# The first token tile split straight from PSUM, the first keys counted alone, and GpSimd for the low parts of w_out in the prologue

## The chip, the cores and the metric

The kernel runs on one core of one Trainium2 chip. The metric is the device time in microseconds (us) of one execution, the median of the runs. The engines are named as in the profile: PE is TensorE, DVE is VectorE, ACT is ScalarE, POOL is GpSimd, and SP is the engine that only issues DMAs here.

## What is computed

The reference chains three blocks: attention with pooled keys and values, a block of two matrix products with a leaky rectifier between them, and a second block with a gated product.

```python
k_p = k.reshape(B, H, Sp, pool, D).mean(axis=3)      # pool = 8, q, k, v: (8, 8, 576, 64)
v_p = v.reshape(B, H, Sp, pool, D).mean(axis=3)
scores = scale * np.matmul(q, k_p.transpose(0, 1, 3, 2))
attn = softmax(scores);  x = attn @ v_p              # then (B*S, H*D) = (4608, 512)
...
h = x @ moe_w_in                                     # (512, 2048)
x = np.maximum(0.01 * h, h) @ moe_w_out              # (2048, 512)
...
a = x @ w1;  b = x @ w2                              # (512, 1024) each
out = ((a * b) @ w3) @ w_out                         # (1024, 1024), (1024, 512)
```

All is float32. The kernel computes each matrix product with three passes of a rounded format: every operand is a high part and a low part (value minus high part), and a product is high x high + high x low + low x high. So each weight and each activation must be split in two before a matmul can use it.

## The kernel before

The work falls in three stages. The **prologue** (the first 107 us) does five pairs of heads of the attention (EARLY = 5; a pair is two heads of one batch, and the four pairs of batch 0 are the x of 576 tokens) and, between their steps, the "fold": w3 @ w_out is formed once, in 64 parts of three matmuls each, from w3 blocks that PE transposes ("turn") and from four blocks of w_out2 that are split into high and low ("split"). The **first block** goes over nine tiles of 512 tokens with 16 steps each (function `tile`), with the remaining pairs of heads laid between the steps. The **second block** follows after 915 us.

The order of the prologue is written out in `start_plan()`, a list that every engine walks through, taking its own share of each entry. GAPS says how many fold parts follow each of a pair's six steps: qk (transposes of queries and keys), scores, normalize, early_turn for head 0, early_turn for head 1 (transposes of the probabilities), and pv (probabilities times values). Engines work through their instructions in order, and wait on semaphores.

A pair's chain goes: keys pooled (DVE L1016), qk (PE L590, L592), copies (DVE L1029, ACT L825), scores (PE L603), maximum and subtraction (DVE L1036, L1039), exp (ACT L835), normalize (DVE L1048 to L1055), early_turn twice (PE L616, copies DVE L1061 and ACT), pv (PE L631), and copy_x (ACT and DVE L1083), which puts the 576 columns of the pair into `x_pair`; SP stores them to `x_scratch` in DRAM. PE may begin the next pair's qk only when copy_x is done (`x_act`, `x_dve`), since both use the same PSUM banks. DVE's values reduction is L1023. L1127 is the low part of a turned w3 block, L1122 the low part of a w_out2 block, L578 any matmul of a high-and-low product.

The x of tile 0 is read back from DRAM: after pair 3 is stored, SP loads 512 columns of all four pairs into `io`, ACT copies them into `act_h` (`high_of_tile`), and DVE subtracts to get `act_l` (`low_of_tile`, L1103). POOL meanwhile fills the slots of w_in and w_out1 (`split`: a cast L384 and a subtraction L387), starting once all four w_out2 blocks are split (`wo2_ready` at 4), and the last six slots only once the fold is done. At the start SP issues the loads of pair 0 (keys, values, queries) on one semaphore `qkv_in`, then w3 block 0 and the four w_out2 blocks. Before ACT's first step of tile 0 it waits until the stores of the folded weights have landed (`fold_stored`).

## Time and profile before

| what | us |
|---|---|
| median of 3 runs | 1552.37 (1551.95 to 1558.0) |
| the profiled execution's own time | 1553.55 |
| its span, first to last instruction | 1551.9 |
| prologue, up to the first matmul of tile 0 | about 107 |
| PE busy | 1504.4 of the span |
| DVE, ACT, POOL busy | 928.6, 444.9, 271.0 |

The span is what the trace covers; the execution's own time has 1.65 us around it. Nearly all of the span is PE work, so what matters is where PE stands idle or waits for an order of events, and that is mostly the prologue.

### The profile page before, as it was taken

How to read it: one execution, taken by the hardware profiler on the slowest of the kernel's cores; microseconds unless marked ns; L12 is line 12 of the kernel's file. 1: busy time of each engine (PE TensorE's matmuls, PEld its weight loads, DVE VectorE, ACT ScalarE, POOL GpSimd, SP SyncE). 2: the span in 40 equal slices, each digit the busy share in tenths (PEclk: the TensorE clock that was granted, in tenths of full speed). 3: DMA queues.
4: the chain of work that ended last, by engine and by line, in shares of the span. 5: the costliest groups of instructions: out<-in, count | busy, mean ns of one | idle time of the engine just before them, and what ended most of it. 6: DMA issues, size and time to landing. Idle time of an engine off the chain costs nothing.

```text
span 1551.9 us, 20652 instructions
## 1 busy us (share of the span) xinstructions
PE 1504.4 (97%) x7564; PEld 1239.2 (80%) x7564; DVE 928.6 (60%) x1351; ACT 444.9 (29%) x780; POOL 271.0 (17%) x282
## 2 busy tenths in 40 slices
PE   6979999999999999999999999999999999999999
PEld 4757777868787778787878888878898889888987
DVE  6768788787887877878863233442542534525423
ACT  3322232232322322223223232322222322323221
POOL 3868978420000000000000002002002001020000
PEclk9989999999999999999999999999999999999999
DMA  7854665542221312222211010464555475546532
GB/s 224 247 153 142 199 221 172 181 130 54 65 80 49 96 38 80 68 51 92 55 43 55 1 46 37 151 223 174 186 234 209 153 281 197 210 177 264 214 124 107
DMA packets 102060, 212.65 MB, mean 137 GB/s; under 512 B 44656, under 2 KB 48752, under 8 KB 102000
## 3 DMA queue, kind: packets, MB, share of 16 engines
q1 hardware_dynamic: 93552, 178.28, 33.8%
q0 software_dynamic: 8448, 33.56, 6.5%
q8 instruction: 39, 0.64, 0.2%
q14 instruction: 21, 0.17, 0.0%
HBM read 162.53 MB, written 49.28 MB: 136 GB/s over the span
## 4 chain that ended last, share of the span: by engine, by line
PE 85%; DVE 9%; issue 2%; ACT 2%; DMA 1%; SPq 0%; DVEq 0%; ACTq 0%
PE ps L578 45%; PE ps L726 23%; PE ps L747 13%; DVE att L1076 2%; PE ps L603 2%; PE ps L631 1%; ACT fr L825 1%; DVE fr L1103 1%; PE ps L590 1%; DVE g L1095 1%; DVE att L1039 1%; DVE att L1048 1%; DVE fr L1090 1%; DMA io<-x_scratch 1%; DVE att L1036 0%
## 5 line engine op out<-in xcount | busy, mean ns | idle before, releaser
L578 PE MATMUL ps<-fr 128*128 128x512 f32 x3648 | 862.5, 393 | 16.6 <-DVE fr L1090 7.9
L578 PEld LDWEIGHTS ps<-fr 128*128 128x128 f32 x3648 | 676.8, 188 | 174.5 <-issue 16.1
L726 PE MATMUL ps<-fr 128*128 128x448 f32 (+1 forms) x1680 | 352.9, 370 | 2.0 <-issue 2.0
L726 PEld LDWEIGHTS ps<-fr 128*128 128x128 f32 x1680 | 315.2, 188 | 37.2 <-issue 3.2
L747 PE MATMUL ps<-fr 128*128 128x512 f32 x864 | 199.4, 389 | 0.0
L373 POOL TENSOR_TENSOR att<-fr 128x896 f32<-128x896 f32 (+1 forms) x5 | 10.9, 2173 | 1018.5 <-DMA fr<-y_scratch 1018.5
L747 PEld LDWEIGHTS ps<-fr 128*128 128x128 f32 x864 | 162.2, 188 | 33.1
L1090 DVE TENSOR_TENSOR fr<-g,fr 128x512 fp32r<-128x512 f32 x144 | 110.2, 766 | 101.1 <-ACT fr L825 101.1
L1095 DVE TENSOR_TENSOR g<-g,ps 128x512 f32<-128x512 f32 x144 | 98.4, 683 | 117.6 <-ACT g L825 116.4
L825 ACT ACTIVATE att<-ps 128x448 f32<-128x448 f32 (+4 forms) x226 | 100.5, 460 | 218.7 <-PE ps L726 133.2
L825 ACT ACTIVATE fr<-g 128x512 fp32r<-128x512 f32 x144 | 91.0, 632 | 251.5 <-DVE g L1095 249.4
L825 ACT ACTIVATE g<-ps 128x512 f32<-128x512 f32 x152 | 90.4, 595 | 237.1 <-PE ps L578 236.9
L1076 DVE STREAM_TRANSPOSE att<-att 32x384 f32<-32x384 f32 x243 | 137.8, 567 | 3.4
L825 ACT ACTIVATE fr<-att 128x448 fp32r<-128x448 f32 (+3 forms) x100 | 65.5, 663 | 179.1 <-DVE att L1201 133.9
L1196 DVE TENSOR_TENSOR att<-att,ps 128x448 f32<-128x448 f32 (+1 forms) x40 | 25.4, 635 | 103.2 <-PE ps L726 103.2
L1184 DVE TENSOR_TENSOR fr<-att,fr 128x448 fp32r<-128x448 f32 (+1 forms) x80 | 51.1, 639 | 52.4 <-ACT fr L825 52.4
L1193 DVE TENSOR_TENSOR att<-att,ps 128x448 f32<-128x448 f32 (+1 forms) x40 | 25.2, 630 | 94.6 <-PE ps L726 94.6
L1016 DVE TENSOR_REDUCE att<-att 72x128 f32<-72x1024 f32 x32 | 62.8, 1964 | 5.8 <-DMA att<-in_q 5.8
L1023 DVE TENSOR_REDUCE att<-att 72x128 f32<-72x1024 f32 x32 | 62.8, 1963 | 0.0
L835 ACT ACTIVATE att<-att 96x864 f32<-96x864 f32 x32 | 29.6, 926 | 99.1 <-DVE att L1039 99.1
L1048 DVE TENSOR_REDUCE att<-att 96x12 f32<-96x864 f32 x32 | 33.5, 1048 | 28.8 <-ACT att L835 28.8
L603 PEld LDWEIGHTS ps<-att 64*96 64x96 f32 x768 | 35.8, 164 | 11.4 <-issue 10.0
(68 smaller groups left out, 871.5 us busy)
## 6 DMA issues: line engine op xcount, KB each, us to landing
fr<-w_w_sums_scratch SPq DMA_DIRECT2D x80, 896.0 KB, 5.7
fr<-w_w_out_split_scratch SPq DMA_DIRECT2D x40, 512.0 KB, 8.2
w_w_sums_scratch<-fr POOLq DMA_DIRECT2D x16, 896.0 KB, 4.6
att<-in_k SPq DMA_DIRECT2D x32, 288.0 KB
att<-in_v SPq DMA_DIRECT2D x32, 288.0 KB
att<-in_q SPq DMA_DIRECT2D x64, 144.0 KB
x_scratch<-att SPq DMA_DIRECT2D x32, 288.0 KB, 2.1
io<-x_scratch SPq DMA_DIRECT2D x9, 1024.0 KB, 5.4
```

The lines of the kernel that those rows point to most:

```text
L578: last = pe.matmul(dst, s_, m_, start=start and j == 0 and e == 0, stop=stop and j == len(terms) - 1 and e == 2)
L603: last = pe.matmul(ps[0:ROWS, SECOND + h, u * SP:(u + 1) * SP], q_t[dims, u * ROWS:(u + 1) * ROWS], k_t[dims, :], start=True, stop=True)
L726: done = pe.matmul(dst, st, mv, start=i < 3 and j == 0 and e == 0, stop=j == 1 and e == 2, skip_group_check=True)
L747: done = pe.matmul(ps[:, n % 4, :], st, mv, start=f == 0 and e == 0, stop=f == 3 and e == 2, skip_group_check=True)
L825: return act.activation(dst, src, ACT.Copy, scale=scale)
L1016: dve.tensor_reduce(k_sum[:, :].rearrange("p (h d) -> p h d", h=2), raw_k[:, :, :].rearrange("p h (j d) -> p h d j", d=D), AX_X, ALU.add). ...
L1023: dve.tensor_reduce(v_sum[:, :, :], raw_v[:, :, :].rearrange("p h (j d) -> p h d j", d=D), AX_X, ALU.add).then_inc(values_pooled, 1)
L1048: dve.tensor_reduce(row_sum[:, :], probs[:, :, :, 0:SP].rearrange("p h u c -> p (h u) c"), AX_X, ALU.add).then_inc(sum_ready, 1)
L1076: last = dve.transpose(dst[keys, :, rows], src[rows, :, keys])
L1090: dve.tensor_tensor(g_l[:, b, :], g[:, b, :], g_h[:, b, :], ALU.subtract).then_inc(g_low, 1)
L1095: dve.tensor_tensor(g[:, b, :], g[:, b, :], ps[:, FIRST + b, :], ALU.max).then_inc(g_ready, 1)
L1184: dve.tensor_tensor(low, sums[:, (n % 2, 2 + n % 2)[t], 0:size], high, ALU.subtract).then_inc(prod_low, 1)
```

## The change

Six edits go together.

1. The first keys are loaded alone and counted by a semaphore of their own, `first_keys`; the queries of pair 0 follow with `first_queries`; the values come after w3 block 0 and w_out2 block 0. DVE pools the first keys when `first_keys` says so.
2. POOL makes the four low parts of w_out2, ahead of its own loads, instead of DVE.
3. For pairs 0 to 3, ACT writes the high part of columns 0 to 511 from PSUM to `act_h` in two pieces (288 and 224 columns), and DVE writes the low part from PSUM to `act_l` in two pieces (`low_of_pair`). The read of `x_scratch` for tile 0, the four ACT copies and the four DVE subtractions of that tile are gone.
4. Only the last 64 columns of these pairs (which belong to tile 1) go through `x_pair` to DRAM.
5. PE waits for `x_act` and `x_dve` at 4 before tile 0.
6. GAPS has one fold part fewer after normalize and one more after pv.

```diff
-    GAPS = (1, 4, 5, 1, 1, 1)
+    GAPS = (1, 4, 4, 1, 1, 2)
...
+            for n in range(4):
+                pool.wait_ge(wo2_high, n + 1)
+                pool.tensor_tensor(slots[:, WO2 + n, :, 1, :], early_block("w_out2", n)[0], slots[:, WO2 + n, :, 0, :],
+                                   ALU.subtract).then_inc(wo2_ready, 1)
             pool.wait_ge(wo2_ready, 4)
...
+            def store_rest(n):
+
+                sp.wait_ge(x_dve, n + 1)
+                sp.dma_start(x_dram[n * P:(n + 1) * P, NT:S], x_pair[:, NT:S]).then_inc(x_stored, DMA)
...
-            load_pair(0, 0)
+            sp.dma_start(raw_k[:, :, :], k_v[0:1, :, 0:2, :].rearrange("b p h n -> p (b h) n")).then_inc(first_keys, DMA)
+            load_queries(0, 0, first_queries)
             load_early("w3", 0)
-            for n in range(4):
+            load_early("w_out2", 0)
+            sp.dma_start(raw_v[:, :, :], v_v[0:1, :, 0:2, :].rearrange("b p h n -> p (b h) n")).then_inc(qkv_in, DMA)
+            for n in range(1, 4):
                 load_early("w_out2", n)
+            sp.wait_ge(first_keys, DMA)
+            sp.wait_ge(first_queries, 2 * DMA)
+            sp.sem_inc(qkv_in, 3 * DMA)
...
-                if what == "qk" and n == EARLY - 1:
-                    sp.wait_ge(w3_turned, F2 // P)
-                    sp.wait_ge(x_stored, PAIRS * DMA)
-                    sp.dma_start(io[:, :, :], x_v[:, :, 0:NT]).then_inc(io_in, DMA)
...
             pe.wait_ge(slot_ready, 1)
+            pe.wait_ge(x_act, PAIRS)
+            pe.wait_ge(x_dve, PAIRS)
             first(0, 0, 0)
...
+            def high_of_pair(n):
+
+                act.wait_ge(pv_done, n + 1)
+                copy(act_h[:, n, 0:HS], ps[:, SECOND, 0:HS], 1.0 / POOL).then_inc(pair_high, 1)
+                copy(act_h[:, n, HS:NT], ps[:, SECOND + 1, 0:NT - HS], 1.0 / POOL).then_inc(x_act, 1)
...
-                if (what, n) == ("normalize", EARLY - 1):
-                    high_of_tile(0, None)
...
+            def low_of_pair(n):
+
+                dve.wait_ge(pair_high, n + 1)
+                dve.scalar_tensor_tensor(act_l[:, n, 0:HS], ps[:, SECOND, 0:HS], 1.0 / POOL, act_h[:, n, 0:HS],
+                                         ALU.mult, ALU.subtract)
+                dve.wait_ge(x_act, n + 1)
+                if n:
+                    dve.wait_ge(x_stored, DMA * n)
+                dve.tensor_scalar(x_pair[:, NT:S], ps[:, SECOND + 1, NT - HS:HS], 1.0 / POOL, None, ALU.mult)
+                dve.scalar_tensor_tensor(act_l[:, n, HS:NT], ps[:, SECOND + 1, 0:NT - HS], 1.0 / POOL, act_h[:, n, HS:NT],
+                                         ALU.mult, ALU.subtract).then_inc(x_dve, 1)
...
-                if what == "split":
-                    dve.wait_ge(wo2_high, n + 1)
-                    dve.tensor_tensor(slots[:, WO2 + n, :, 1, :], early_block("w_out2", n)[0], slots[:, WO2 + n, :, 0, :],
-                                      ALU.subtract).then_inc(wo2_ready, 1)
...
-                    if n == EARLY - 1:
-                        low_of_tile(0, None)
```

The change moves instructions in three places. The first is PE's order at the end of the prologue, from the qk of pair 4 to the first matmuls of tile 0 (line numbers of each kernel its own; L578 and L599 are both the matmuls of a high-and-low product, x3 being one fold part, L616 and L640 are early_turn, L631 and L655 are pv). Before:

```order
L590 MATMUL ps<-ident,att 128x96 x6
L592 MATMUL ps<-ident,att 128x72
L578 MATMUL ps<-fr 128x512 x3
L603 MATMUL ps<-att 96x72 x12
L578 MATMUL ps<-fr 128x512 x27
L616 MATMUL ps<-ident,att 72x96 x6
L578 MATMUL ps<-fr 128x512 x3
L616 MATMUL ps<-ident,att 72x96 x6
L631 MATMUL ps<-att 64x288 x4
L578 MATMUL ps<-fr 128x512 x12
```

PE in the same place of the changed kernel:

```order
L614 MATMUL ps<-ident,att 128x96 x6
L616 MATMUL ps<-ident,att 128x72
L599 MATMUL ps<-fr 128x512 x3
L627 MATMUL ps<-att 96x72 x12
L599 MATMUL ps<-fr 128x512 x24
L640 MATMUL ps<-ident,att 72x96 x6
L599 MATMUL ps<-fr 128x512 x3
L640 MATMUL ps<-ident,att 72x96 x6
L599 MATMUL ps<-fr 128x512 x3
L655 MATMUL ps<-att 64x288 x4
L599 MATMUL ps<-fr 128x512 x12
```

One fold part, the last of the 64, has moved from before the first early_turn to between the second early_turn and pv.

The second place is DVE at the same end of the prologue, from the normalization of pair 4 to the first step of tile 0 (L1103 is `low_of_tile`, L1095 and L1090 belong to tile 0). Before:

```order
L1055 TENSOR_TENSOR att<-att 96x12x72
L1103 TENSOR_TENSOR fr<-io,fr 128x512 x4
L1061 COPY att<-ps 72x288 x2
L1016 TENSOR_REDUCE att<-att 72x128
L1083 TENSOR_SCALAR att<-ps 128x288
```

DVE in the changed kernel, from the early_turn copies of pair 3 on, with `low_of_pair` of that pair and then pair 4:

```order
L1099 COPY att<-ps 72x288
L1172 TENSOR_TENSOR fr<-ps,fr 128x512 x2
L1099 COPY att<-ps 72x288
L1052 TENSOR_REDUCE att<-att 72x128
L1127 SCALAR_TENSOR_TENSOR fr<-ps,fr 128x288
L1132 TENSOR_SCALAR att<-ps 128x64
L1133 SCALAR_TENSOR_TENSOR fr<-ps,fr 128x224
...
L1093 TENSOR_TENSOR att<-att 96x12x72
L1099 COPY att<-ps 72x288 x2
L1052 TENSOR_REDUCE att<-att 72x128
L1121 TENSOR_SCALAR att<-ps 128x288
```

The four subtractions of the tile are gone from between the normalization and the copies; each of pairs 0 to 3 ends with three instructions where one stood; and the low parts of the last w3 block (L1172) stand between the two copies of pair 3.

The third place is POOL's start, before its first loads. Before, the loads follow the identity matrix at once:

```order
L308 MEMSET ident 128x128
L310 ISA
L310 AFFINE_SELECT ident<-ident 128x128
L315 DMA raw<-in_moe_w_in 128x4x128
L317 DMA raw<-in_moe_w_out 128x512
```

In the changed kernel:

```order
L311 MEMSET ident 128x128
L313 ISA
L313 AFFINE_SELECT ident<-ident 128x128
L397 TENSOR_TENSOR fr<-io,fr 128x2x512 x2
L397 TENSOR_TENSOR fr<-raw,fr 128x2x512 x2
L318 DMA raw<-in_moe_w_in 128x4x128
L320 DMA raw<-in_moe_w_out 128x512
```

Four subtractions of 128x1024 now stand on POOL ahead of its loads.

## Rows read from the trace of the kernel before

**Rows 1.** Busy time by stage: window, length, busy time of PE, PEld, DVE, ACT, POOL, granted clock.
```profile
0.00:107.00 107.00, 78.85 (x512) 59.50 (x513) 75.07 (x96) 33.13 (x63) 61.22 (x59) 0.96 0.72 214
...
410.00:511.00 101.00, 99.70 (x536) 79.11 (x535) 80.60 (x121) 29.07 (x54) 0.00 (x0) 1.00 0.25 67
```
**Rows 2.** The chain that ended last, end of the prologue: start, duration, what.
```profile
84.38 2.56 DMA x_scratch<-att
87.01 9.15 DMA io<-x_scratch
96.19 0.64 ACT fr L825
96.85 5.37 DVE fr L1103 x4
102.21 0.38 DVE att L1061
...
104.46 2.19 PE ps L631 x8
106.65 4.22 PE ps L578 x12
```
**Rows 3.** The same chain at the very start.
```profile
2.24 5.16 DMA att<-in_q
7.42 1.88 DVE att L1016
```
**Rows 4.** PE in order of time, pair 0: start, duration, instruction, [idle before, releaser].
```profile
15.92 3.00 PE L578 MATMUL ps<-fr 128*128 128x512 f32 x12 [1.67 <-DVE fr L1122]
22.18 1.66 PE L578 MATMUL ps<-fr 128*128 128x512 f32 x6 [3.26 <-DVE fr L1122]
...
25.94 0.66 PE L616 MATMUL ps<-ident,att 96*72 96x96 f32 x6
```
**Rows 5.** DVE in order of time, two low parts of w_out2.
```profile
14.55 2.36 DVE L1122 TENSOR_TENSOR fr<-io,fr 128x1024 fp32r<-128x1024 f32 x2
```
**Rows 6.** POOL's subtraction of the same size: count, busy us, mean ns, idle before.
```profile
L387 POOL TENSOR_TENSOR fr<-raw,fr 128x1024 f32 x14 | 33.8, 2411 | 3.0 <-POOL fr L384 3.0
```
**Rows 7.** DVE in order of time, last instruction of normalize in pairs 1 and 2.
```profile
43.98 1.05 DVE L1055 TENSOR_TENSOR att<-att 96x864 f32<-96x864 f32 x1
...
58.88 2.88 DVE L1055 TENSOR_TENSOR att<-att 96x864 f32<-96x864 f32 x1
```
**Rows 8.** POOL in order of time, beside the second of these.
```profile
58.44 2.41 POOL L387 TENSOR_TENSOR fr<-raw,fr 128x1024 f32 x1 [0.18 <-POOL fr L384]
```
**Rows 9.** DVE in order of time, ends of pairs 2 and 3.
```profile
64.54 1.97 DVE L1016 TENSOR_REDUCE att<-att 72x128 f32<-72x1024 f32 x1
66.43 0.44 DVE L1083 TENSOR_SCALAR att<-ps 128x288 f32<-128x288 f32 x1
...
79.13 1.27 DVE L1127 TENSOR_TENSOR fr<-ps,fr 128x512 fp32r<-128x512 f32 x2
```
**Rows 10.** PE in order of time: pairs 3 and 4, and tile 0.
```profile
67.02 0.69 PE L590 MATMUL ps<-ident,att 96*128 96x96 f32 x6 [0.16 <-DVE att L1083]
...
80.92 0.66 PE L616 MATMUL ps<-ident,att 96*72 96x96 f32 x6 [0.24 <-DVE att L1061]
...
84.45 0.69 PE L590 MATMUL ps<-ident,att 96*128 96x96 f32 x6
...
93.33 0.66 PE L616 MATMUL ps<-ident,att 96*72 96x96 f32 x6
...
102.72 1.15 PE L616 MATMUL ps<-ident,att 96*72 96x96 f32 x6 [8.02 <-DVE att L1061]
...
111.23 2.99 PE L578 MATMUL ps<-fr 128*128 128x512 f32 x12
```
**Rows 11.** Busy time by stretch, columns as in rows 1.
```profile
100.00:110.00 10.00, 6.68 (x23) 4.43 (x24) 5.30 (x6) 0.82 (x2) 8.77 (x8) 0.53 0.47 161
```
**Rows 12.** The eight stores of the folded weights, from issue to landing.
```profile
DMA to landing us min/median/max: 2.0/4.7/8.5
```

More of the change, by code:

```diff
@@ L165, in build @@
         fold_stored = [sem("fold_stored0"), sem("fold_stored1")]
+        first_keys = sem("first_keys")
+        first_queries = sem("first_queries")
         qkv_in = sem("qkv_in")
@@ L187, in build @@
         io_in = sem("io_in")
+        pair_high = sem("pair_high")
         high_ready = sem("high_ready")
@@ L435, in load_pair, with load_queries @@
                                  .rearrange("b p h n -> p (b h) n")).then_inc(qkv_in, DMA)
+                load_queries(b, i, qkv_in)
+            def load_queries(b, i, arrived):
                 for h in range(2):
@@ L438, in load_pair @@
                                  q_v[bass.ds(b, 1), 2 * i + h].rearrange("b p u d -> p (b u) d")
-                                 ).then_inc(qkv_in, DMA)
+                                 ).then_inc(arrived, DMA)
             def load_next_pair(n, b, i):
@@ L489, in _ @@
                 if what == "pv":
-                    store_pair(n, n // PAIRS, n % PAIRS)
+                    if n < PAIRS:
+                        store_rest(n)
+                    else:
+                        store_pair(n, n // PAIRS, n % PAIRS)
                 if what == "fold" and more[0] == FOLDS - 1:
@@ L506, in tile @@
                 store_tile(t, y_rows(t))
+            sp.wait_ge(w3_turned, F2 // P)
             with sp.Fori(0, TILES - 3) as t:
@@ L582, in qk @@
             def qk(n):
-                pe.wait_ge(qkv_in, 4 * DMA * (n + 1))
+                if isinstance(n, int) and n == 0:
+                    pe.wait_ge(first_queries, 2 * DMA)
+                else:
+                    pe.wait_ge(qkv_in, 4 * DMA * (n + 1))
                 pe.wait_ge(keys_pooled, n + 1)
@@ L822, in _ @@
             act.sem_inc(out_act, BASE)
+            act.sem_inc(high_ready, KT)
             def copy(dst, src, scale=1.0):
@@ L863, in high_of_tile @@
             def high_of_tile(tile, steps):
-                act.wait_ge(io_in, DMA * (tile + 1))
-                if steps is not None:
-                    act.wait_ge(first_done, steps)
+                act.wait_ge(io_in, DMA * tile)
+                act.wait_ge(first_done, steps)
                 for kt in range(KT):
@@ L903, in _ @@
                 if what == "pv":
-                    copy_x(n)
+                    if n < PAIRS:
+                        high_of_pair(n)
+                    else:
+                        copy_x(n)
             for e in (0, 1):
@@ L1008, in _ @@
                 dve.sem_inc(counted, BASE)
+            dve.sem_inc(low_ready, KT)
             dve.memset(probs[:, :, :, SP:ROWS], 0.0).then_inc(zeros_set, 1)
             def pool_keys(n):
-                dve.wait_ge(qkv_in, 4 * DMA * (n + 1))
-                if not (isinstance(n, int) and n == 0):
+                if isinstance(n, int) and n == 0:
+                    dve.wait_ge(first_keys, DMA)
+                else:
+                    dve.wait_ge(qkv_in, 4 * DMA * (n + 1))
                     dve.wait_ge(qk_turned, n)
@@ L1019, in pool_values @@
             def pool_values(n):
-                if not (isinstance(n, int) and n == 0):
+                if isinstance(n, int) and n == 0:
+                    dve.wait_ge(qkv_in, 4 * DMA)
+                else:
                     dve.wait_ge(pv_done, n)
@@ L1098, in low_of_tile @@
             def low_of_tile(tile, steps):
-                if steps is not None:
-                    dve.wait_ge(first_done, steps)
+                dve.wait_ge(first_done, steps)
                 for kt in range(KT):
@@ L1142, in _ @@
                 if what == "pv":
-                    copy_x(n)
+                    if n < PAIRS:
+                        low_of_pair(n)
+                    else:
+                        copy_x(n)
             leaky(0, 0)
```

## The prediction

> **What bounds the kernel now.** I read the busy time by stage first. From the first tile on PE is nearly full: 99.70 us of 101 in a late stretch. In the prologue it works 78.85 us of 107 [rows 1]. So time is to be had in the prologue, and a gain there should last: behind it stands a chain of PE work whose length no edit touches. I then read the chain of waits at the prologue's end [rows 2]. The x of tile 0 goes to DRAM and comes back: the store takes 2.56 us and the load 9.15, ACT makes the first high part, DVE the four low parts in 5.37, and behind these in DVE's queue stands the small copy (L1061) that the second early_turn of pair 4 waits for. PE stands idle for 8.02 us before that early_turn, at 102.72 [rows 10]. Third, the start: the chain waits until 7.42 for the loads of pair 0, then pools keys for 1.88 [rows 3]. Fourth, PE in order of time: in pair 0 it waits 1.67 and 3.26 us for low parts of w_out2 [rows 4], and from pair 1 on for the end of the pair on DVE [rows 10].
>
> **The change, part by part.** I work in the clock of the old trace, and shift it where something moves.
>
> *The end of the prologue (the large term).* Pair 4 keeps its order up to the first early_turn, which was at 93.33 [rows 10]. One fold part fewer stands ahead of it, but DVE's normalize ended only about 0.15 us before it, so I take no gain there. From then on nothing of tile 0 stands in ACT's or DVE's queue. The first early_turn ends near 93.95, its copy (L1061) takes 0.4 [rows 2], and one fold part lies beside it. The second early_turn runs from 94.55 to 95.1, with copies until 95.55, and the moved fold part (0.75) beside them ends at 95.8. Then comes pv: 2.19 in the old trace, but at half clock (the granted clock in that stretch is 0.53 [rows 11], a mean over time at the level of 1.2 GHz and at 2.4, after eight idle microseconds), so 1.15: it ends at 96.95. The first 12 matmuls of tile 0 took 4.22 there against 2.99 at the full clock [rows 2, 10]; less what overlaps, 2.85, and the next qk 0.55. The matmuls that began at 111.23 begin at 100.35: **-10.9**. Some 9 of it is the idle time, 2 the clock.
>
> *The start.* 288 KB of values no longer stand ahead of the queries. The pair's 864 KB landed 5.2 us after the first bytes began to move [rows 3], so a third of them is at most 1.7, and keys that land with the first third are pooled (1.88) while the queries still arrive: qk starts when the later of the two is there, near 6.3 instead of 9.3. Bounds: 1.5 (queries hardly earlier) and 4.5 (both at the rate of bytes alone); I take 3.0.
>
> *The low parts on POOL.* DVE made two in 2.36 [rows 5], 1.2 each; POOL's subtraction of this size takes 2.41 [rows 6]. The price is on the path, since the fold waits for them. POOL cannot start before ACT's first high part, which stands behind the copies of w3 block 0: near 11.9. So they are ready at about 14.3, 16.7, 19.5 and 21.9; DVE had the last two near 22.1 and 23.3, after a wait of its own, because it did the maximum and subtraction first. PE's fold parts 4 and 5 then start at 19.5 instead of 22.18 [rows 4], 6 and 7 at 21.9, and early_turn, 25.94 before, comes at 23.4: 2.5 earlier. DVE, rid of 4.8 us, has normalize ready by then. The next fold part is released by DVE's low part of w3 block 1, at 24.3 to 24.4, 2.8 earlier than before. The start and the POOL edit together: **-2.8**; POOL gives back part of what the start wins. If POOL's subtraction is stretched to 2.7, it is -1.6. With its loads freed 1.5 us sooner, POOL's slots are ready long before PE needs them.
>
> *x from PSUM.* Before, each pair ended with DVE's keys (1.97), then copy_x (0.44), then qk 0.15 later [rows 9, 10]. Now DVE has three instructions: one of 288 columns (0.44, by L1083), one of 64 (0.18), one of 224 (0.38), so +0.6 on a pair where DVE is last. ACT's two copies lie beside the keys. Pair 0: covered by the two fold parts after pv. Pair 1: the low parts of a w3 block (1.3 us on DVE) now come after x and not before; what PE then has before qk (a turn and two fold parts, 2.3 us) keeps its old time: 0. Pair 2: **+0.6**. Pair 3: the turn of the last w3 block and its low parts (1.27 [rows 9]) move between the two early_turns, so the second one, at 80.92 before [rows 10], slips by 0.5 and the DVE copy behind it by 0.8; with the 0.6: **+1.4**. The stores of 64 columns stand in for 288 KB each and nobody is late for them; the lost load also frees SP, which held pair 5's loads and two stores behind it.
>
> *GAPS.* The part moved behind pv is free: PE has waits of its own ahead of early_turn and of the next qk.
>
> *POOL in DVE's way.* Normalize of pair 1 ends with a 1.05 us instruction; the same took 2.88 in pair 2 [rows 7], and it ends 0.94 after POOL's subtraction that began at 58.44 and took 2.41 [rows 8]. So DVE's instruction stood until POOL's was over. One more like it is in pair 3 (1.94 instead of 0.2), 3.6 us in all. That is what the Trainium skill states (SBUF — State Buffer, SBUF: two separate sides): the shared port pair is an exclusive lock, held for a whole instruction. The trace agrees, at 1.8 us a hit. The change moves DVE by about 2.8 and POOL by 1.5, so the hits fall anew: POOL's subtraction covers 2.4 of every 5.7 us. With the shifted times I find a hit in each of pairs 1, 2 and 3, of 1.4 to 2.2 us, but a shift of 1 us takes two away. I take the old sum, 3.6, plus or minus 2: **0**.
>
> Sum: -10.9 - 2.8 + 0.6 + 1.4 = **-11.7**. The profiled execution took 1553.55, which gives 1541.9; it lies 1.2 over the median of the runs, 1552.37, which gives **1540.7**.
>
> **The rivals.**
> 1. *The fold's last store becomes the wait.* ACT's first step of tile 0 waits until it has landed. The last part is now done at 95.8, copied by 96.4, issued at once; the stores took 2.0 to 8.5, median 4.7 [rows 12], and the step is due at 99.8. With 2.0 to 3.4 nothing happens, and I expect the short end, since the tile load, 9.15 us of traffic beside such a store, is gone. With 5 to 8.5 the step comes 1.6 to 5 late, and scores, which stand behind DVE's part of it, and PE with them: gain 7 to 10, about 1544.
> 2. *DVE hits all three, and POOL's low parts are slow.* Three hits in pairs 1 to 3, as at the shifted times, cost 5.2 instead of 3.6, and if DVE also stands behind POOL's four subtractions in pair 0 (two of normalize's instructions are of the kind that stood still), the start wins 1 and not 2.8. Gain 8.3: 1544. This is the way it goes if the exclusive lock that the Trainium skill states (same page and section) holds at the phases I worked out. The other way (no hit at all, and keys early) gives 11.7 + 3.6 + 1 = 16: 1536.
> 3. *Slower.* PE starts earlier and waits for POOL between fold parts (three waits of 1 to 3 us). If its clock then stays at half for the first pairs, as it did for 0.53 of a stretch after one long idle time [rows 11], each us of PE work at that level costs another. PE is busy for three quarters of the prologue, so 11.7 are eaten up once 11.7 us of full-speed work in excess of its slack run at half clock, and +8 needs 20. Against it: before, PE had idle gaps of 1.67 and 3.26 in the same place and the 3 us for 12 matmuls behind the first is full speed [rows 4]. Time then 1560.
> 4. *The change does little*: the load of tile 0 was hidden. Against it stand 8 us of idle PE. Gain under 5: 1549.
>
> **How the numbers follow.** The forecast's own case 0.60 (1538 to 1543), rival 1 0.13, rival 2 0.12 with 0.08 for its fast side, rival 4 0.04, rival 3 0.03. The range 1536 to 1546 holds the first, the fast side and nearly all of rivals 1 and 2. A measurement can tell about 0.5%, 7.8 us, from no change: the line is 1544.6. Of rivals 1 and 2 about a third, of the main case next to nothing lies above it: faster 0.87, same 0.11, slower 0.02.
>
> **What would show it.** In the changed trace: no wait for a load of x before tile 0; PE's gap between the two early_turns of pair 4 under 1 us; granted clock 1.00 between 85 and 105; PE's first transposes near 6.3; fold parts 4 and 5 released by POOL; tile 0's first matmul near 95. Wrong would be: ACT's first step released by a store (rival 1), stretched normalize in three pairs (rival 2), 12 matmuls of the fold in over 4 us (rival 3), or a loss behind the prologue, where POOL's preparation now overlaps 12 us more of the tiles.

## The result and the profile after

The changed kernel is a little faster, by less than forecast: 1546.7 us median of 22 runs (1543.66 to 1563.07) against 1558.17 for the kernel before in 22 runs (1551.39 to 1565.15). The ratio of the means is 0.995, with a 95% interval of 0.9932 to 0.9967. That is 7.8 us of 1558, between 5.1 and 10.6; the forecast was 11.7, and its 1540.7 us lies below every run of the changed kernel.

Two things about these numbers. The medians differ by 11.5 us, close to the forecast, but this is no support for it: 12 of the 22 runs of the changed kernel lie between 1543.7 and 1547.2 and the rest up to 1563, and the median falls into the dense part, so the means are the fairer measure. And the forecast was taken off the 1552.37 us of three runs; 22 runs of the same kernel gave 1558.17. That base was 5.8 us too low, and nearly all of the 6.0 us between 1540.7 and the median is that base, so the absolute time says little about the steps of the sum; they have to be judged in the traces. The profiled execution of the changed kernel took 1560.52 us, one of its slowest, and that of the kernel before 1553.55, one of its faster ones, so the traces are good for places and mechanisms, and the ratio for the size.

The chain that ended last, in the changed kernel's trace, is to be held against [rows 3] and against the end of [rows 2]. Columns: start, duration, what.

```profile
3.39 8.75 DMA att<-in_v
12.16 1.92 DVE att L1061
14.08 1.20 DVE fr L1172 x2
...
19.41 2.30 DVE att L1089
22.00 2.94 DVE att L1093
...
43.29 3.04 DVE att L1093
...
49.91 2.12 PE ps L655 x8
52.03 1.90 PE ps L668 x8
...
96.08 0.69 PE ps L640 x6
96.77 0.73 PE ps L599 x3
98.06 0.72 PE ps L599 x3
98.78 1.12 PE ps L655 x8
99.90 2.96 PE ps L599 x12
```

(In this kernel L1061 pools values, L1172 is the low part of a turned w3 block, L1089 and L1093 are normalize, L655 is pv, L668 a turn, L640 early_turn, L599 a matmul of a high-and-low product.) The round trip through DRAM is gone, and pv takes 1.12 and the first 12 matmuls 2.96, where [rows 2] had 2.19 and 4.22. But the chain now starts at the values' load, and goes through three stretched instructions of normalize.

PE in order of time, same trace, shows what that does: the transposes of each pair (L614 with six, [rows 10] has those of before), and pair 1's slow stretch.

```profile
6.56 1.19 PE L614 MATMUL ps<-ident,att 96*128 96x96 f32 x6 [6.56 <-DVE att L1052]
...
15.38 5.46 PE L599 MATMUL ps<-fr 128*128 128x512 f32 x12 [3.30 <-DVE fr L1172]
21.73 1.66 PE L599 MATMUL ps<-fr 128*128 128x512 f32 x6 [0.89 <-POOL fr L397]
...
25.56 0.66 PE L640 MATMUL ps<-ident,att 96*72 96x96 f32 x6
...
33.42 0.69 PE L614 MATMUL ps<-ident,att 96*128 96x96 f32 x6
...
46.38 0.69 PE L640 MATMUL ps<-ident,att 96*72 96x96 f32 x6 [3.71 <-DVE att L1093]
...
49.84 2.19 PE L655 MATMUL ps<-att 72*64 72x288 f32 x8
51.96 1.97 PE L668 MATMUL ps<-ident,io 128*128 128x128 f32 x8
...
55.64 0.66 PE L614 MATMUL ps<-ident,att 96*128 96x96 f32 x6
...
70.11 0.69 PE L614 MATMUL ps<-ident,att 96*128 96x96 f32 x6
...
87.30 0.69 PE L614 MATMUL ps<-ident,att 96*128 96x96 f32 x6
...
103.22 2.99 PE L599 MATMUL ps<-fr 128*128 128x512 f32 x12
```

Reading it against the starts of before (34.12, 51.17, 67.02, 84.45, and 111.23 for the last): PE is 0.7 us early at pair 1, 4.5 late at pair 2, 3.1 late at pair 3, 2.9 late at pair 4, and 8.0 early at the second set of tile matmuls. From pair 4's qk to that set it took 15.9 us, where it took 26.8. Between 49.8 and 53.9 us the granted clock is 0.50, the lower level; the first row of 5.46 us is something else: there the granted clock is 1.00, and PE pauses between the twelve matmuls.

The third thing to read is what comes behind. From one tile's first qk to the next, tile 0 takes 112.2 us in this trace (102.69 to 214.90) and tile 1 109.5; before it was 106.0 each (110.70 to 216.67 for tile 0), and in both traces most tiles without POOL's work beside them take 102.2. In tile 0 every wait of PE that the trace shows ends with an instruction of DVE, none with POOL's slots: 4.5 us in sum before, 7.5 in the changed kernel. DVE's lines of tiles 0 and 1 say why. First before, then after; columns: count, busy us, mean ns, idle before.

```profile
L1090 DVE TENSOR_TENSOR fr<-g,fr 128x512 fp32r<-128x512 f32 x32 | 29.7, 929 | 22.5 <-ACT fr L825 22.5
...
L1103 DVE TENSOR_TENSOR fr<-io,fr 128x512 fp32r<-128x512 f32 x8 | 8.4, 1111 | 0.1
```

```profile
L1140 DVE TENSOR_TENSOR fr<-g,fr 128x512 fp32r<-128x512 f32 x31 | 34.7, 1120 | 21.8 <-ACT fr L852 21.8
L1152 DVE TENSOR_TENSOR fr<-io,fr 128x512 fp32r<-128x512 f32 x8 | 10.0, 1304 | 0.1
```

The same subtraction of 128x512 takes 1120 ns on average instead of 929. And after PE's waits at the end of tile 0 come 12 matmuls at a granted clock of 0.50. First PE of the kernel before at that place, then of the changed kernel:

```profile
213.82 3.02 PE L578 MATMUL ps<-fr 128*128 128x512 f32 x12 [1.42 <-DVE fr L1090]
```

```profile
205.72 0.93 PE L599 MATMUL ps<-fr 128*128 128x512 f32 x3 [1.56 <-DVE fr L1152]
207.40 1.21 PE L655 MATMUL ps<-att 72*64 72x288 f32 x8 [0.74 <-DVE att L1114]
209.61 5.49 PE L599 MATMUL ps<-fr 128*128 128x512 f32 x12 [1.00 <-DVE fr L1140]
```

Not all that this trace lost is the change's. The second block begins at 998.10 in the trace of before (not at 915) and takes 553.8 us; in the changed kernel's trace it takes 557.3, though no edit touches it. Over all traces of this case it takes 552.8 to 557.3.

### The profile page after: what moved, and what is told of

Read it like the earlier page. It is cut to its first block, busy times and chain, and to the rows that moved or that the text cites. A ratio compares the mean times of both kernels' runs of the same rounds, so it can differ in the third digit from the quotient of the medians.

```text
span 1558.5 us, 20641 instructions
## 1 busy us (share of the span) xinstructions
PE 1517.3 (97%) x7564; PEld 1247.3 (80%) x7564; DVE 928.7 (60%) x1351; ACT 445.1 (29%) x780; POOL 277.5 (18%) x286
## 4 chain that ended last, share of the span: by engine, by line
PE 84%; DVE 10%; issue 4%; ACT 2%; DMA 1%; SPq 0%; DVEq 0%; ACTq 0%
PE ps L599 43%; PE ps L750 23%; PE ps L771 13%; DVE att L1114 2%; PE ps L655 2%; PE ps L627 1%; DVE g L1145 1%; ACT fr L852 1%; DVE fr L1152 1%; PE ps L614 1%; DVE att L1077 1%; DVE att L1086 1%; ACT att L862 1%; DVE att L1074 1%; DVE fr L1140 1%
## 5 line engine op out<-in xcount | busy, mean ns | idle before, releaser
L599 PE MATMUL ps<-fr 128*128 128x512 f32 x3648 | 872.4, 396 | 17.9 <-DVE fr L1140 9.0
L599 PEld LDWEIGHTS ps<-fr 128*128 128x128 f32 x3648 | 682.5, 190 | 178.8 <-issue 20.6
L376 POOL TENSOR_TENSOR att<-fr 128x896 f32<-128x896 f32 (+1 forms) x5 | 10.9, 2173 | 1016.7 <-DMA fr<-y_scratch 1016.7
L1140 DVE TENSOR_TENSOR fr<-g,fr 128x512 fp32r<-128x512 f32 x144 | 114.3, 794 | 101.0 <-ACT fr L852 101.0
L852 ACT ACTIVATE att<-ps 128x448 f32<-128x448 f32 (+3 forms) x222 | 98.9, 461 | 217.3 <-PE ps L750 135.7
L1242 DVE TENSOR_TENSOR att<-att,ps 128x448 f32<-128x448 f32 (+1 forms) x40 | 25.4, 635 | 103.2 <-PE ps L750 103.2
L1061 DVE TENSOR_REDUCE att<-att 72x128 f32<-72x1024 f32 x32 | 63.0, 1969 | 3.8 <-DMA att<-in_v 3.8
```

Of the source, the lines that this page charges most:

```text
L599: last = pe.matmul(dst, s_, m_, start=start and j == 0 and e == 0, stop=stop and j == len(terms) - 1 and e == 2)
L852: return act.activation(dst, src, ACT.Copy, scale=scale)
L1061: dve.tensor_reduce(v_sum[:, :, :], raw_v[:, :, :].rearrange("p h (j d) -> p h d j", d=D), AX_X, ALU.add).then_inc(values_pooled, 1)
L1140: dve.tensor_tensor(g_l[:, b, :], g[:, b, :], g_h[:, b, :], ALU.subtract).then_inc(g_low, 1)
```

## The experiments

Each was timed against the kernel before in the same job, and the ratio is that of the means; the medians of different jobs are not to be compared. "qk 1" is the start of the transposes of pair 1, "tile 0 from" the first matmul of tile 0, both of the one profiled run.

| kernel | ratio to before, 95% interval | median us | qk 1 | tile 0 from | tile 0, tile 1 us |
|---|---|---|---|---|---|
| before | 1 | 1558.17 | 34.12 | 106.58 | 106.0, 106.0 |
| changed | 0.9950, 0.9932 to 0.9967 | 1546.70 | 33.42 | 99.83 | 112.2, 109.5 |
| x_only | 0.9983, 0.9962 to 1.0004 | 1555.23 | 34.27 | 99.64 | 113.5, 106.9 |
| low_on_dve | 0.9956, 0.9935 to 0.9978 | 1549.91 | 34.91 | 100.30 | 108.4, 105.0 |
| values_third | 0.9932, 0.9914 to 0.9950 | 1546.69 | 32.69 | 101.25 | 107.3, 105.0 |
| pool_pinned | 0.9952, 0.9930 to 0.9974 | 1551.54 | 32.07 | 93.35 | 115.4, 108.8 |
| start_only | 1.0006, 0.9981 to 1.0031 | 1557.75 | 33.46 | 103.90 | 108.9, 108.9 |
| before_prep_late | 0.9992, 0.9972 to 1.0011 | 1554.90 | 34.19 | 105.50 | 103.2, 102.2 |
| after_prep_late | 0.9969, 0.9950 to 0.9989 | 1552.22 | 32.80 | 104.54 | 104.2, 102.2 |
| third_pinned_late | 0.9933, 0.9909 to 0.9957 | 1547.72 | 32.19 | 96.64 | 105.7, 102.2 |
| before_quarters | 0.9948, 0.9929 to 0.9966 | 1549.50 | 34.21 | 102.60 | 106.5, 104.0 |
| x_only_quarters | 0.9894, 0.9870 to 0.9918 | 1541.88 | 34.22 | 98.97 | 106.6, 102.7 |
| after_quarters | 0.9914, 0.9895 to 0.9932 | 1544.62 | 36.25 | 98.63 | 106.1, 102.5 |
| third_quarters | 0.9905, 0.9887 to 0.9923 | 1543.11 | 33.96 | 98.40 | 106.1, 103.2 |
| x_start_quarters | 0.9890, 0.9865 to 0.9915 | 1540.12 | 34.22 | 96.27 | 104.6, 104.0 |
| x_gaps_quarters | 0.9925, 0.9899 to 0.9950 | 1544.87 | 34.16 | 98.55 | 105.5, 102.8 |
| x_pool_quarters | 0.9900, 0.9874 to 0.9925 | 1540.13 | 33.80 | 98.40 | 105.9, 102.3 |
| all_but_pool_quarters | 0.9898, 0.9874 to 0.9922 | 1542.18 | 34.40 | 99.96 | 105.7, 104.6 |

### One part of the change at a time

**x_only** is the kernel before with `high_of_pair`, `low_of_pair` and `store_rest` of the change, and nothing else of it.

> The kernel before with only the x of tile 0 split straight from PSUM (and the 64-column stores); start, low parts of w_out2 and GAPS as before. Theory A (the x part is worth what was forecast, and the start and POOL edits are worth little and cost it back in pairs 1 to 3): PE's first matmul of tile 0 comes at or before 99 us, the ratio to the kernel before is 0.993 to 0.995, as good as the whole change. Theory B (the longer end of each pair is what ate the gain): pairs 1 to 3 each grow by 1 us or more, the first matmul of tile 0 comes at 101 or later, and the ratio is 0.996 to 1.0.

It begins tile 0 at 99.64, 6.9 us early, and its second set of tile matmuls at 103.05 instead of 111.23. Yet the ratio is 0.9983, which neither theory foresaw: only pair 1 is longer by over 1 us (19.0 instead of 17.1), and the gain is lost behind the prologue: by the first qk of tile 2 (322.92 against 322.71) nothing is left of it. PE's waits in tile 0, all for DVE, sum to 10.0 us where they summed to 4.5. In tile 0 DVE stands again and again in its subtraction of two SBUF operands (0.69 when free), while POOL's is under way. DVE in order of time, then POOL:

```profile
104.82 2.63 DVE L1127 TENSOR_TENSOR fr<-g,fr 128x512 fp32r<-128x512 f32 x1 [0.70 <-ACT fr L839]
...
111.04 2.21 DVE L1127 TENSOR_TENSOR fr<-g,fr 128x512 fp32r<-128x512 f32 x1 [0.79 <-ACT fr L839]
```

```profile
104.52 2.37 POOL L390 TENSOR_TENSOR fr<-raw,fr 128x1024 f32 x1 [0.18 <-POOL fr L387]
...
110.30 2.40 POOL L390 TENSOR_TENSOR fr<-raw,fr 128x1024 f32 x1 [0.18 <-POOL fr L387]
```

POOL's 104.52 and 2.37 end at 106.89, DVE's ends 0.56 later; 110.30 and 2.40 end at 112.70, DVE's 0.55 later.

**low_on_dve** puts back DVE's low parts of w_out2:

```diff
-            for n in range(4):
-                pool.wait_ge(wo2_high, n + 1)
-                pool.tensor_tensor(slots[:, WO2 + n, :, 1, :], ...).then_inc(wo2_ready, 1)
...
+                if what == "split":
+                    dve.wait_ge(wo2_high, n + 1)
+                    dve.tensor_tensor(slots[:, WO2 + n, :, 1, :], ...).then_inc(wo2_ready, 1)
```

> The whole change, but DVE makes the four low parts of w_out2 as before. Theory A: with POOL out of the way normalize of pair 0 has no stretched instruction (1.05 us instead of 2.94), PE's early_turn of pair 0 comes at 24 to 25 us instead of 25.6, and the ratio to the kernel before is 0.992 to 0.995. Theory C (POOL is the better place): DVE is behind by its 4.8 us of work, early_turn comes at 26.5 or later, and tile 0 begins at 101 or later.

Normalize of pair 0 has no stretched instruction (1.05 us), as theory A has it, and still early_turn comes at 26.63 instead of 25.56, as theory C has it. In the changed kernel's trace early_turn did not wait for normalize either. So the stretched instructions are not what holds pair 0. POOL is the better place by 1.1 us there. Tile 0 begins at 100.30, not at 101, and the ratio, 0.9956, can't be told from that of the change.

**values_third** moves one load:

```diff
             load_queries(0, 0, first_queries)
+            sp.dma_start(raw_v[:, :, :], ...).then_inc(qkv_in, DMA)
             load_early("w3", 0)
             load_early("w_out2", 0)
-            sp.dma_start(raw_v[:, :, :], ...).then_inc(qkv_in, DMA)
```

> The whole change, but the values of pair 0 are loaded right after its queries, ahead of w3 block 0 and w_out2 block 0. Theory A (the values, landing at 12.1 us, hold DVE's queue and through it the first fold parts): the values' pooling starts at 8.5 to 10.5 instead of 12.16, PE's first fold part comes 1.5 us or more earlier than 15.38, and at most 1.5 us of it is left at pair 1's qk, since POOL's low parts come next. Rival: the fold waits for w_out2 block 0 and its low part anyway; the first fold part stays at 15 or later and nothing moves.

DVE pools the values at 8.54 and not 12.16, with no wait for their load. But the first fold part starts at 15.94, released by POOL's low part, so the rival was right on it: what follows is w_out2's load, its high part and its low part. Pair 1's qk is 0.7 us earlier (32.69).

**start_only** has the new order of loads and `first_keys`, `first_queries` alone.

> The kernel before with only the new order of the first loads and the semaphores for the first keys and queries. Theory A (the values, landing at 12 us, hold DVE, and what is won at qk is lost by the first fold part): PE's first transposes at 6.6 instead of 9.43, but pair 1's qk at 33.5 or later instead of 34.12, and a ratio of 0.998 to 1.002. The forecast's step (the 3 us of the start are carried on): pair 1's qk at 31.5 and a ratio of 0.998 or lower.

Theory A, as far as one run tells: transposes at 6.83, pair 1's qk at 33.46, ratio 1.0006. PE of this kernel shows where 2.6 us of gain become 0.7 (L1140 is the low part of w_out2 here):

```profile
6.83 1.19 PE L604 MATMUL ps<-ident,att 96*128 96x96 f32 x6 [6.83 <-DVE att L1032]
...
15.24 5.13 PE L589 MATMUL ps<-fr 128*128 128x512 f32 x12 [3.27 <-DVE fr L1140]
21.51 1.67 PE L589 MATMUL ps<-fr 128*128 128x512 f32 x6 [1.14 <-DVE fr L1140]
```

The fold parts wait 3.27 us for the low part of w_out2 where they waited 1.67 [rows 4], and the 12 matmuls then need 5.13 us, at a granted clock of 1.00, so with pauses between them.

### Is it POOL's phase?

**pool_pinned** ties POOL's first ten slots to the pairs:

```diff
-            with pool.Fori(0, W3T // 2) as i:
+            for i in range(W3T // 2):
                 s = i * 2
+                pool.wait_ge(probs_ready, i + 1)
```

> The whole change, but POOL fills two slots after each pair's normalize has ended (it waits on the semaphore of the finished probabilities), so that its subtractions do not stand beside normalize in the prologue. Theory A (phase of POOL against normalize): normalize of pair 1 ends with 1.05 us instead of 3.03, PE keeps its full clock behind it (pv of pair 1 in 1.2 us instead of 2.19), pair 2's qk comes at 51.5 to 52.5 instead of 55.64, tile 0 begins at 95.5 to 97 instead of 99.83, and the ratio falls to 0.990 to 0.993. Rival (the loss comes from the order of PE, a turn behind pv): pair 2's qk stays at 54 or later.

In the prologue theory A came true, and the gain was larger than it said; the ratio missed. The last instruction of normalize in pair 1, 3.03 us in the changed kernel, and the pv behind it:

```profile
41.93 1.05 DVE L1094 TENSOR_TENSOR att<-att 96x864 f32<-96x864 f32 x1
```

```profile
45.68 1.19 PE L656 MATMUL ps<-att 72*64 72x288 f32 x8
...
49.12 0.66 PE L615 MATMUL ps<-ident,att 96*128 96x96 f32 x6
```

Pair 2's qk is at 49.12, 6.5 us earlier than in the change (51.5 to 52.5 was expected). Of these, 1.4 were there at pair 1's qk already, with the same two stretched instructions in pair 0, and 5.2 come in pair 1, which takes 17.1 us as before the change. Tile 0 starts at 93.35 (95.5 to 97 expected). And still the ratio is 0.9952. PE is 14.5 us ahead of the kernel before at the second set of tile matmuls, and tiles 0 and 1, at 115.4 and 108.8 us, take back 12.2. What POOL does not do in the prologue it does in tile 0, and most of the gain is lost there.

**before_prep_late, after_prep_late, third_pinned_late** start POOL's preparation of the second block at tile 6:

```diff
+            pool.wait_ge(first_done, 96)
             for n in range(2 * STEPS2):
                 prep(n)
```

> The kernel before, with one edit: POOL starts the preparation of the second block's weights (16 sets of sums and 8 splits, 122 to about 340 us) only when tile 6 begins, near 630 us. Theory D (POOL's preparation, beside DVE in tiles 0 and 1, is what makes them longer than the 102.2 us of a later tile, by locking DVE out and by the clock that PE loses behind the waits): tile 0 takes 103 to 104 us instead of 106.0, tile 1 102.2 instead of 106.0, the later tiles stay, and the ratio to the kernel before is 0.995 or a little lower. Rival (tiles 0 and 1 are long for another reason, as the first passes of the loop): they keep their 106.

> The changed kernel with the same edit. Theory D: its 8 us of prologue are all kept, since tile 0 (112.2 us in the changed kernel's trace) and tile 1 (109.5) fall to 103 to 104 and 102.2; tile 1 ends 8 us earlier than in the kernel before with that edit, and the ratio to the kernel before is 0.988 to 0.991. Rival (the prologue's gain is given back wherever POOL stands): the two kernels with late preparation are within 4 us of each other.

> The changed kernel with three edits: the values of pair 0 loaded third, POOL's slots filled behind each normalize of the prologue, and POOL's preparation late. Theory A and D together: tile 0 begins at 91.5 to 93.5 us as with the pinned fills (93.35), tile 0 takes 103 to 105 us and tile 1 102.2, and the ratio to the kernel before is 0.984 to 0.988, the best of all. Rival: pinned fills push POOL's last slots into tile 0, where they cost what they saved; then tile 0 takes 108 or more and the ratio is no better than with late preparation alone.

The places are as theory D has them: tile 0 and tile 1 fall to 103.2 and 102.2, 104.2 and 102.2, 105.7 and 102.2. DVE of before_prep_late in these two tiles, against 929 and 1111 ns in the kernel before:

```profile
L1091 DVE TENSOR_TENSOR fr<-g,fr 128x512 fp32r<-128x512 f32 x33 | 24.0, 728 | 23.2 <-ACT fr L826 23.2
...
L1104 DVE TENSOR_TENSOR fr<-io,fr 128x512 fp32r<-128x512 f32 x8 | 5.0, 687 | 0.1
```

So POOL is what stretches them. The times are not as expected: 0.9992, 0.9969, 0.9933. POOL's preparation begins at 713.98 in before_prep_late, beside the end of tile 5 (counted from 0; the expectation had it at 630). Tile 5 now takes 106.7, 106.6 and 105.1 us, and the part after it is 3 to 5 us longer than before. The cost moved with the work. The two kernels with late preparation differ by 0.0023, or 3.6 us, which is what the rival said; but the profiled prologue of after_prep_late is slow itself (tile 0 from 104.54 with the code of the change, whose trace has 99.83): it has stretched instructions in normalize of pairs 0, 1 and 2 (in pair 2 of 3.11 us), the change's trace in pairs 0 and 1.

**The quarters** cut POOL's large subtractions in four:

```diff
-                pool.tensor_tensor(slots[:, bass.ds(slot, 1), :, 1, :], ...).then_inc(slot_ready, 1)
+                for e in range(2):
+                    for c in (slice(0, 256), slice(256, 512)):
+                        last = pool.tensor_tensor(slots[:, bass.ds(slot, 1), e:e + 1, 1, c], ...)
+                last.then_inc(slot_ready, 1)
...
-                pool.tensor_tensor(staged[:, 1, :], seven, staged[:, 0, :], ...).then_inc(prep_low, 1)
+                for c in range(4):
+                    last = pool.tensor_tensor(staged[:, 1, 224 * c:224 * c + 224], ...)
+                last.then_inc(prep_low, 1)
```

> The kernel before, with POOL's large subtractions (of the slots and of the second block's sums) each cut into four of a quarter of the size, so that DVE stands behind 0.7 us of POOL at the most instead of 2.4. Lock theory: the stretched instructions of normalize (2.88 and 1.94 us) take at most 1.8, tile 0 and tile 1 fall from 106.0 us each to 103.5 to 105, and the ratio to the kernel before is 0.995 to 0.999; POOL's own time for a slot grows by some 0.4 us and nobody waits for it. Rival (what stretches DVE is not POOL's instruction but traffic): the same stretches as before and a ratio of 1.0.

This is the experiment that decides between the lock and the traffic. The same arithmetic in smaller pieces makes the kernel before 0.5% faster, 0.9948. DVE's last instruction of normalize in pair 1, of this kernel, beside POOL's four pieces:

```profile
44.14 1.28 DVE L1060 TENSOR_TENSOR att<-att 96x864 f32<-96x864 f32 x1
```

```profile
36.27 2.80 POOL L392 TENSOR_TENSOR fr<-raw,fr 128x256 f32 x4 [0.18 <-POOL fr L387]
...
42.38 3.62 POOL L392 TENSOR_TENSOR fr<-raw,fr 128x256 f32 x4 [0.26 <-POOL fr L387]
```

The four take 2.80 when alone and 3.62 when DVE gets in between; DVE's instruction takes 0.23 us more than its free 1.05, where the stretched one of [rows 7] took 1.83 more. No instruction of normalize in this trace takes over 1.28 us. Tile 1 falls to 104.0 us, tile 0 stays at 106.5 in that run, a little off the expectation. Cutting the instructions also shifts when POOL works, so the trace of one kernel would not exclude luck of phase; but the ratio falls in each of the four kernels that got the quarters (before, x_only, the change, values_third).

> The x part of the change alone, with the same quartered POOL subtractions. With POOL's phase out of the comparison, theory A2 (the x part has the forecast worth of 10.9 less about 2 for the longer ends of pairs): it begins tile 0 at 97 to 98.5 us, its second set of tile matmuls comes 8 to 10 us before that of the kernel before with quarters, and the ratio to the kernel before is 0.990 to 0.993. Theory D2 (an earlier tile 0 gives part of it back, since POOL's work falls deeper into it): tile 0 is 2 us or more longer than with the kernel before with quarters, and the ratio is 0.994 to 0.996.

Theory A2: tile 0 is as long as in before_quarters (106.6 and 106.5), and the ratio, 0.9894, is 0.0054 below it, 8.4 us. Its second set of matmuls, at 102.35, comes 5.2 us before that of before_quarters, short of the expected 8 to 10, as the prologue of before_quarters is itself 3.7 us shorter than that of the kernel before. In the traces 1.3 us more come in tile 1, and 1.5 in tile 4, which takes 103.7 in before_quarters; such a tile stands in several traces, at changing places.

> The changed kernel with quartered POOL subtractions, the four low parts of w_out2 too. Lock theory: normalize of pairs 0 and 1 takes no instruction over 1.8 us (2.94 and 3.03 in the changed kernel), PE does not lose its clock in pair 1, tile 0 begins at 95.5 to 97.5 instead of 99.83, tiles 0 and 1 are under 106, and the ratio to the kernel before is 0.989 to 0.992. Rival: the ratio stays at 0.995.

> The same with the values of pair 0 loaded third. Theory A (the values hold DVE): another 0.5 to 1.5 us at pair 1's qk, a ratio 0.0005 to 0.001 below the last one. Rival: no difference, since w_out2's low parts come later than the values.

0.9914 and 0.9905: the ratio falls by 0.0036 by the quarters alone, though the two intervals still touch at 0.9932. No instruction of normalize in pairs 0 and 1 takes over 1.29 us, pv of pair 1 takes 1.19, and DVE's subtraction of 128x512 in tiles 0 and 1 takes 842 ns on average instead of 1120. The theory's numbers for the prologue were too good (tile 0 from 98.63), because the low parts of w_out2 come later: PE waits 2.41 us for the third one, until 22.95, and pair 1's qk is at 36.25. The values loaded third give 0.0009, inside the intervals.

**One edit more than the x part**, all with quarters (the low parts of w_out2 on POOL in one piece each where they are there):

> The x part plus the new start, with the values of pair 0 loaded third (low parts on DVE, GAPS as before, POOL's subtractions quartered). Theory S (the start is carried on when neither values nor POOL stand in its way): pair 1's qk at 31.5 to 33 us instead of 34.22, tile 0 begins 1 to 2.5 us before that of the x part alone (98.97), and the ratio to the kernel before is 0.988 to 0.989. Rival (the splits of w_out2 bound pair 0 whatever the start does, since their loads land when they land): pair 1's qk at 33.5 or later, the ratio as with the x part alone, 0.989 to 0.990.

> The x part plus the new GAPS only. Theory G0 (the moved fold part is free): the same as the x part alone within 1 us at every pair and a ratio of 0.988 to 0.991. Theory G1 (the new GAPS puts the last turn between the two early_turns of pair 3, and costs it 1 us or more there): pair 3 is 1 us or more longer than with the x part alone (16.5 us from qk to qk), and nothing is won back.

> The x part plus the four low parts of w_out2 on POOL, in one instruction each. Theory P (POOL's low parts come later and hold the fold and normalize of pair 0): early_turn of pair 0 at 26.5 to 29 us instead of 25.94, pair 1's qk 0.5 to 3 us later than 34.22, and a ratio 0.0005 to 0.002 over that of the x part alone. Rival (the edit frees 4.8 us of DVE and wins): pair 1's qk at 33.5 or before.

> Everything but the low parts on POOL, values third, POOL's subtractions quartered. If S holds and G0 holds, this is the fastest: 0.987 to 0.989. If only P holds, it equals the x part alone: 0.989 to 0.990. If G1 holds and S does not, it is slower than the x part alone: 0.991.

Start: the rival holds at pair 1, whose qk is at 34.22 in both kernels, although the transposes of pair 0 started 2.4 us earlier. Tile 0 begins 2.7 us earlier than with the x part alone (96.27), but that comes from pairs 1 and 2 (17.9 and 15.1 us instead of 19.5 and 16.2) and not from the start. PE of x_start_quarters (L1172 is the low part of w_out2, L669 a turn):

```profile
7.02 1.19 PE L615 MATMUL ps<-ident,att 96*128 96x96 f32 x6 [7.02 <-DVE att L1053]
...
9.25 1.97 PE L669 MATMUL ps<-ident,g 128*128 128x128 f32 x8 [0.92 <-DMA g<-in_moe_w]
...
20.95 2.93 PE L600 MATMUL ps<-fr 128*128 128x512 f32 x6 [1.95 <-DVE fr L1172]
```

The six matmuls at 20.95 take 2.93 us; they took 1.66 in [rows 4]. The granted clock between 20.9 and 23.9 us is 0.50: PE reaches them earlier, waits, and does them at the lower of its two levels. GAPS: in G1's direction, since pair 3 is 17.2 us from qk to qk against 16.5, but by 0.7 and not by 1 us, and the intervals of the ratios (0.9925 and 0.9894) overlap. Low parts on POOL: pair 1's qk at 33.80, 0.4 earlier, ratio 0.9900: neither theory; it costs and gives nothing that these runs can tell. The whole without them is at 0.9898, as the x part alone. So no edit beside the x part is shown to gain or lose anything. Every kernel with quarters and the x part lies at 0.989 to 0.9925 and is faster than the kernel before; the intervals of x_start_quarters, x_only_quarters, x_pool_quarters, all_but_pool_quarters and third_quarters end below 0.9932, where the change's begins.

## Why the prediction missed

The measured 7.8 us is two thirds of the forecast 11.7, and the base of the forecast was 5.8 us too low. In the sum the largest term and the longer ends of pairs held. The start was wrong in size, the price of POOL in pair 1 was averaged away, and a loss behind the prologue had no term.

- **The end of the prologue, -10.9: right.** From pair 4's qk to the second set of tile matmuls 26.8 us became 15.9. The half-clock pv and matmuls are gone with the idle time, as forecast; the fold's store held nobody (ACT's first step came at 102.97, right behind its 12 matmuls).
- **The longer ends of pairs, +0.6 and +1.4: right.** Pair 2 took 14.5 instead of 15.9 us, and pair 3 17.2 instead of 17.4; but the two stretched instructions of before, the 2.88 us of [rows 7] and one of 1.94 where the same takes 0.19 in pair 1, were not there in this trace. Without them, 1.83 and 1.74 us, the pairs grew by 0.5 and 1.5.

```profile
43.49 0.19 DVE L1051 TENSOR_SCALAR att<-att 96x12 f32<-96x12 f32 x1
...
75.93 1.94 DVE L1051 TENSOR_SCALAR att<-att 96x12 f32<-96x12 f32 x1
```

- **The start and POOL's low parts, -2.8: wrong in size; -0.7 measured.** PE's transposes came at 6.56, near the forecast 6.3. POOL's first two low parts were ready at about 14.5 and 16.8, as forecast, but the third and fourth at about 21.7 and 24.0 and not at 19.5 and 21.9. POOL in the changed kernel:

```profile
12.10 4.68 POOL L397 TENSOR_TENSOR fr<-io,fr 128x1024 fp32r<-128x1024 f32 x2 [10.48 <-ACT fr L852]
19.32 4.70 POOL L397 TENSOR_TENSOR fr<-raw,fr 128x1024 fp32r<-128x1024 f32 x2 [2.54 <-ACT fr L852]
```

  It waited 2.54 us for ACT's third high part, which stands behind exp of pair 0, and exp behind DVE's maximum and subtraction, which stand behind the values and w3's low parts. The prediction gave the values' landing no term: they landed at 12.1. So the third low part released PE at 21.73, only 0.45 us earlier than before. DVE's normalize of pair 0 also stood twice behind POOL (2.29 and 2.94 us), but early_turn of pair 0 did not wait for it, and pool_pinned has the same two and reaches pair 1's qk at 32.07. x_start_quarters has the values early and DVE's own low parts, and pair 1's qk is still where it was without the new start: the step from the first transposes to the later fold parts, over ACT's high parts, was what the term had wrong.
- **POOL in DVE's way, 0 +/- 2 for pairs 1 to 3, and pair 1 unchanged: wrong.** Pair 1 took 5.2 us more (22.2 instead of 17.1). Of it 2.0 is the hit that I had worked out at the shifted times and then averaged away, and 3.2 comes behind normalize, after 3.71 us of waiting, where PE runs at the lower clock: pv 2.19 instead of 1.19, the turn 1.97 instead of 1.04, three fold matmuls 1.63 instead of 0.94, six 2.22 where six take 1.65. pool_pinned removes hit and slow clock together, and all 5.2 us of pair 1. In pairs 2 and 3 this trace has no hit, so over pairs 1 to 3 stretching was 2.0 instead of 3.6 us; it is the clock behind the one hit that the term left out. (Between the two ends in [rows 7] and [rows 8] lie 0.91 us and not 0.94, which changes nothing.)
- **GAPS, 0: not told apart.** x_gaps_quarters has pair 3 0.7 us longer than the x part alone, and a ratio whose interval overlaps.
- **"A gain there should last": the step that failed most.** I took the chain behind the prologue as PE work that nothing touches. A loss there stands among the signs of being wrong, but it had no term in the sum and no chance among the rivals. But POOL works until about 340 us beside DVE, and DVE is what PE waits for in tiles 0 and 1. x_only is 8.2 us early at its second set of tile matmuls and 0.17% (2.6 us) faster in the end; the changed kernel's trace loses 6.2 us in tile 0 and 3.5 in tile 1; before_prep_late takes POOL away from there and gets 103.2 and 102.2; with quarters on both sides the x part is worth 8.4 us. That comparison is between jobs: 0.0054 with quarters and 0.0017 without differ by about as much as their intervals allow. The Trainium skill (SBUF — State Buffer, SBUF: two separate sides) says of the shared port pair that whoever gets it holds it for the whole instruction, and that a VectorE operation with two SBUF inputs has to have it when a GpSimd operation that reads SBUF is under way. The trace of x_only agrees: DVE's subtraction of two SBUF operands took 2.63 us and ended 0.56 after POOL's. I had applied the rule to normalize alone, and not to the same kind of instruction in every step of the tiles.

Rival 2 named the lock, but only in the prologue: its two stretched instructions in pair 0 came, and a start worth less than 1 us, but one hit in pairs 1 to 3 and not three. That its 8.3 us lie near the measured 7.8 is luck. Rival 3's sign, 12 matmuls of the fold in over 4 us, was there (5.46), but at the full granted clock; a half clock through the first pairs did not come. Neither did the fold's store as a wait, nor a hidden load.

Open: how much of the gain is lost in tiles 0 and 1 on average. One profiled run stands for each kernel; tile 0 goes from 106 to 115 us among those with whole subtractions and early preparation. values_third, whose profiled run took 1546.81 us, like the median of the changed kernel, loses only 1.3 us in tile 0 and wins 1.0 in tile 1. That POOL's hits fall anew in each run is inferred from traces of different kernels with the same code in the prologue; no kernel was profiled twice. Open too is why the change is worth 3.1 us less than the x part alone when both have quarters (0.9914 and 0.9894, with intervals that overlap).

## What to carry to other kernels

A gain in a prologue is not safe because the engine that bounds the rest is full: look at what else runs beside that rest at a fixed pace, and which engine it holds up. When one engine's instruction has to stand until another's is over, as DVE's subtractions did behind POOL's 2.4 us here, the length of the one's instruction is the other's worst wait, so cut long ones even if their sum grows (2.4 to 2.8 us here). And price a collision that you can work out as it falls, not as an average, with the clock that the idle time behind it costs.

## What the runs showed of the hardware

- POOL's subtraction of 128x1024 in one piece takes 2.4 us, in four pieces 2.8; cutting it, and that of 128x896, is worth 0.5% of this kernel, with no other edit (before_quarters, 0.9948).
- DVE's subtraction of 128x512 with both operands in SBUF takes 0.69 us when free and up to 2.63 beside POOL's; on average in tiles 0 and 1 it takes 929 ns in the kernel before, and 728 where POOL's preparation is put off.
- PE's granted clock fell to 0.50 behind waits that are short one by one: after 1.56, 0.74 and 1.00 us of waiting between short pieces, 12 matmuls took 5.49 us instead of 3.02, and in the same trace one tile later again, after 0.77, 0.75 and 0.51 us. In the trace of the kernel before the same place in tile 0, with waits of 1.57, 0.59 and 1.42 us, kept the full clock.
- Two kernels with the same code in the prologue (the change and after_prep_late) begin tile 0 at 99.83 and at 104.54 us.
